# Transposes on 64 rows of the array in a fused attention and two-layer MLP kernel

### What does this kernel compute?

```python
# x (2, 4096, 192), weight_gen (2, 4096, 8, 7); all float32
w = exp(weight_gen - max over the 7 taps);  w = w / (sum over the taps + 1e-9)
x_pad = 6 zero rows ahead of each batch's x
att[b, s, h, :] = sum over k of w[b, s, h, k] * x_pad[b, s + k, h, :]     # 8 heads of 24 columns
a = att.reshape(8192, 192)
h = maximum(a @ moe_w_in, 0)                 # (192, 2048)
y = (h * h) @ moe_w_out                      # (2048, 192)
h2 = y @ moe2_w_in                           # (192, 2048)
out = (h2 * clip(h2 + 3, 0, 6) / 6) @ moe2_w_out
```

### What was edited?

Each transpose now takes 64 rows of the array. Input rows 0 to 63 are turned into PSUM bank 0 and rows 64 to 127 into bank 1. The attention block needs 16 transposes instead of 8 (the second set, for features 64 to 191, fills all 128 partitions, of which the upper 64 are used), the output 12 instead of 8. The output's last 64 features are laid out for it on 128 partitions by two additions of 256 columns instead of one of 512. The copies that read the turned data follow the new order: `copy_out` has two instructions instead of one, the others read and write with permuted columns. Waits for the turns' inputs stand ahead of `second_body` instead of behind it, and the last chunk is stored with one transfer instead of two.

```diff
@@ -229,6 +229,16 @@
             return (slice(0, J), slice(0, N)) if half is None else (
                 slice(half * JHALF, (half + 1) * JHALF), slice(half * HALF, (half + 1) * HALF))
 
+        def by_rows(tokens, half=None):
+
+            rows, _ = whole(half)
+            return tokens.rearrange("p (j h q) -> p h j q", j=J, h=2)[:, :, rows, :]
+
+        def turned(ps, part, half=None):
+
+            rows, _ = whole(half)
+            return ps[part * REST:, :, part * HALF:(part + 1) * HALF].rearrange("p h (j q) -> p h j q", j=J)[:, :, rows, :]
+
         def gated_value(g):
 
             if isinstance(g, int) and g < GATED.stop:
...
@@ -307,12 +317,9 @@
                 load_chunk(i + 2)
             for c in range(CHUNKS - 4, CHUNKS - 1):
                 store_chunk(c)
-            for half, copied in enumerate([(out_copied, CHUNKS), (out_scaled, 1)]):
-                sp.wait_ge(*copied)
-                at = (2 * (CHUNKS - 1) + half) * (J // 2 * D)
-                sp.dma_start(out_rows[:, at:at + J // 2 * D],
-                             out_sb[:, half].rearrange("p b d -> p (b d)")).then_inc(out_stored, 16)
-            sp.wait_ge(out_stored, 16 * (CHUNKS + 1))
+            sp.wait_ge(out_scaled, 1)
+            store_chunk(CHUNKS - 1)
+            sp.wait_ge(out_stored, 16 * CHUNKS)
 
 
         @block.gpsimd
...
@@ -375,10 +382,10 @@
                 _, cols = whole(half)
                 n = c + 2 if half is None else 2 * c + half
                 act.wait_ge(att_turned, n + 1)
-                act.activation(dst[:, 0, cols], ps[:, 0, cols], ACT.Copy).then_inc(x1_hi, 1)
-                act.activation(dst[0:REST, 2, cols], ps[0:REST, 1, cols], ACT.Copy).then_inc(x1_hi, 1)
+                act.activation(by_rows(dst[:, 0], half), turned(ps, 0, half), ACT.Copy).then_inc(x1_hi, 1)
+                act.activation(by_rows(dst[REST:P, 3], half), turned(ps, 1, half), ACT.Copy).then_inc(x1_hi, 1)
                 act.wait_ge(x1_hi, 2 * n + 2)
-                act.activation(dst[REST:P, 3, cols], dst[0:REST, 2, cols].bitcast(fp32), ACT.Copy).then_inc(x1_dup, 1)
+                act.activation(dst[0:REST, 2, cols], dst[REST:P, 3, cols].bitcast(fp32), ACT.Copy).then_inc(x1_dup, 1)
 
             def copy_y(c, steps, ps):
 
...
@@ -407,12 +414,23 @@
                     act.wait_ge(mm2_done, steps + 1)
                 act.activation(o_cross[:, :], ps[REST:P, 1, :], ACT.Copy).then_inc(o_copied, 1)
 
-            def copy_out(c, banks=2):
+            def copy_out(c):
 
                 act.wait_ge(out_turned, c + 1)
                 if not isinstance(c, int) or c >= 1:
                     act.wait_ge(out_stored, 16 * c)
-                act.activation(out_sb[:, 0:banks].rearrange("p a b d -> p a (b d)"), y2_ps[:, 0:banks, 0:J // 2 * D],
+                act.activation(out_sb[:, :, :, 0:P].rearrange("p a b (h q) -> p h (a b) q", h=2),
+                               y2_ps[:, :, 0:HALF].rearrange("p h (j q) -> p h j q", j=J), ACT.Copy, scale=1.0 / 6.0)
+                act.activation(out_sb[:, :, :, P:D], y2_ps[:, :, HALF:2 * D].rearrange("p a (b q) -> p a b q", b=JHALF),
+                               ACT.Copy, scale=1.0 / 6.0).then_inc(out_copied, 1)
+
+            def copy_lower_out(c):
+
+                act.wait_ge(out_turned, c + 1)
+                act.wait_ge(out_stored, 16 * c)
+                act.activation(out_sb[:, :, :, 0:REST].rearrange("p a b q -> p (a b) q"),
+                               y2_ps[:, 0, 0:HALF].rearrange("p (j q) -> p j q", j=J), ACT.Copy, scale=1.0 / 6.0)
+                act.activation(out_sb[:, 0, :, P:D], y2_ps[:, 0, HALF:2 * D].rearrange("p (b q) -> p b q", b=JHALF),
                                ACT.Copy, scale=1.0 / 6.0).then_inc(out_copied, 1)
 
             def iteration(i, prep, last):
...
@@ -563,14 +581,12 @@
                 ins.then_inc(piece_lo, 1)
 
             def split_x1_lo(c, dst, ps, half=None):
-                _, cols = whole(half)
                 before = 2 * c + 4 if half is None else 4 * c + 2 * half
-                dve.wait_ge(x1_hi, before + 1)
-                dve.tensor_tensor(dst[:, 1, cols], ps[:, 0, cols], dst[:, 0, cols].bitcast(fp32),
+                dve.wait_ge(x1_hi, before + 2)
+                dve.tensor_tensor(by_rows(dst[:, 1], half), turned(ps, 0, half), by_rows(dst[:, 0].bitcast(fp32), half),
                                   ALU.subtract).then_inc(x1_lo, 1)
-                dve.wait_ge(x1_hi, before + 2)
-                dve.tensor_tensor(dst[REST:P, 2, cols], ps[0:REST, 1, cols], dst[0:REST, 2, cols].bitcast(fp32),
-                                  ALU.subtract).then_inc(x1_lo, 1)
+                dve.tensor_tensor(by_rows(dst[REST:P, 2], half), turned(ps, 1, half),
+                                  by_rows(dst[REST:P, 3].bitcast(fp32), half), ALU.subtract).then_inc(x1_lo, 1)
 
             def gate(g, layer, slot, width=N):
 
...
@@ -605,7 +621,8 @@
 
             def add_o(c, ps):
                 dve.wait_ge(o_copied, 2 * c + 2)
-                dve.tensor_tensor(o_rest[:, :], ps[0:REST, 1, :], o_cross[:, :], ALU.add).then_inc(o_added, 1)
+                dve.tensor_tensor(o_rest[0:REST, :], ps[0:REST, 1, 0:HALF], o_cross[:, 0:HALF], ALU.add)
+                dve.tensor_tensor(o_rest[REST:P, :], ps[0:REST, 1, HALF:N], o_cross[:, HALF:N], ALU.add).then_inc(o_added, 1)
 
             def iteration(i, prep, last):
                 g0 = first_step(i) if isinstance(i, int) else dve.snap(i * (2 * STEPS) + STEPS)
...
@@ -732,8 +749,10 @@
             add_o(CHUNKS - 1, y1_ps)
             dve.wait_ge(out_turned, CHUNKS)
             dve.wait_ge(out_stored, 16 * (CHUNKS - 1))
-            dve.tensor_scalar(out_sb[:, 1].rearrange("p b d -> p (b d)"), y2_ps[:, 1, 0:J // 2 * D], 1.0 / 6.0, None,
-                              ALU.mult).then_inc(out_scaled, 1)
+            dve.tensor_scalar(out_sb[:, :, :, REST:P].rearrange("p a b q -> p (a b) q"),
+                              y2_ps[:, 1, 0:HALF].rearrange("p (j q) -> p j q", j=J), 1.0 / 6.0, None, ALU.mult)
+            dve.tensor_scalar(out_sb[:, 1, :, P:D], y2_ps[:, 1, HALF:2 * D].rearrange("p (b q) -> p b q", b=JHALF), 1.0 / 6.0,
+                              None, ALU.mult).then_inc(out_scaled, 1)
 
 
         @block.tensor
...
@@ -868,27 +887,27 @@
 
             def turn_att(c, ps, half=None):
 
-                pe.wait_ge(prep_done, prep_value(c, f"add{TAPS - 1}", half or 0))
                 toks, _ = whole(half)
                 for j in range(toks.start, toks.stop):
-                    cols = slice(j * P, (j + 1) * P)
-                    pe.transpose(ps[:, 0, cols], acc[:, j * D:j * D + P], ident[:, :])
-                    ins = pe.transpose(ps[0:REST, 1, cols], acc[:, j * D + P:(j + 1) * D], ident[:, :])
+                    for part in range(2):
+                        out = slice(part * HALF + j * REST, part * HALF + (j + 1) * REST)
+                        src = acc[:, j * D + part * REST:j * D + part * REST + P]
+                        for bank, r in enumerate(ROWS_OF):
+                            ins = pe.transpose(ps[:, bank, out], src[r, :], ident[r, r], tile_position=(r.start, 0))
                 ins.then_inc(att_turned, 1)
 
-            def turn_out(c):
-
-                if isinstance(c, int) and c == CHUNKS - 1:
-                    pe.wait_ge(o_copied, 2 * c + 1)
-                else:
+            def turn_out(c, final=0):
+
+                for j in range(J):
+                    for bank, r in enumerate(ROWS_OF):
+                        pe.transpose(y2_ps[:, bank, j * REST:(j + 1) * REST], o_main[r, j * P:(j + 1) * P], ident[r, r],
+                                     tile_position=(r.start, 0))
+                if final:
                     pe.wait_ge(o_added, c + 1)
-                for j in range(J):
-                    pe.transpose(y2_ps[:, j // 2, (j % 2) * D:(j % 2) * D + P], o_main[:, j * P:(j + 1) * P], ident[:, :])
-                if isinstance(c, int) and c == CHUNKS - 1:
-                    pe.wait_ge(o_added, c + 1)
-                for j in range(J):
-                    ins = pe.transpose(y2_ps[:, j // 2, (j % 2) * D + P:(j % 2 + 1) * D], o_rest[:, j * P:(j + 1) * P],
-                                       ident[0:REST, 0:REST])
+                for j in range(JHALF):
+                    for bank, r in enumerate(ROWS_OF):
+                        ins = pe.transpose(y2_ps[:, bank, HALF + j * REST:HALF + (j + 1) * REST], o_rest[r, j * P:(j + 1) * P],
+                                           ident[r, r], tile_position=(r.start, 0))
                 ins.then_inc(out_turned, 1)
 
             def iteration(i, prep, last):
...
@@ -913,11 +932,15 @@
                     first_body(g0 + s, inn, out_of(s - LAG - 1), s >= STEPS + 2 or s < 2)
                     if s == STEPS + LAG:
                         pe.wait_ge(out_copied, i - 1)
+                    if s == 5:
+                        pe.wait_ge(o_added, i - 1)
```

(20 more changed lines are left out.)

### What did one profiled run look like?

One profiled execution on the slowest core, in us unless ns is written; L12 is line 12 of the kernel. 1 busy time (PEld: TensorE's weight loads), 2 busy tenths in 40 slices (PEclk: granted clock), 3 DMA queues, 4 the chain that ended last, 5 costly groups with the idle time before them and its releaser, 6 DMA issues.

```text
span 1200.7 us, 25920 instructions
## 1 busy us (share of the span) xinstructions
PE 1184.8 (99%) x10616; PEld 1063.3 (89%) x10616; DVE 895.6 (75%) x981; ACT 682.7 (57%) x786; POOL 3.7 (0%) x11
## 2 busy tenths in 40 slices
PE   7999999999999999999999999999999999999998
PEld 6999898898988979899898988989889798998997
DVE  7888687786867778687786867868677786875564
ACT  5877645556555555555556455565555556555554
POOL 1000000000000000000000000000000000000000
PEclk9999999999999999999999999999999999999999
DMA  7211000010000001000010000100000010000000
GB/s 206 79 61 51 1 19 34 11 39 0 17 33 17 33 0 49 1 17 33 0 50 0 17 33 13 37 0 17 33 17 33 0 49 1 13 0 1 14 1 28
DMA packets 12960, 31.65 MB, mean 26 GB/s; under 512 B 1156, under 2 KB 7938, under 8 KB 12928
## 3 DMA queue, kind: packets, MB, share of 16 engines
q1 hardware_dynamic: 12928, 31.19, 8.1%
HBM read 24.89 MB, written 6.29 MB: 26 GB/s over the span
## 4 chain that ended last, share of the span: by engine, by line
PE 96%; DVE 2%; DMA 1%; ACT 0%; issue 0%; SPq 0%; DVEq 0%; ACTq 0%
PE h_ps L771 43%; PE y_ps L782 30%; PE y_ps L791 19%; PE h_ps L932 1%; PE y_ps L875 1%; PE y_ps L886 1%; PE y_ps L876 1%; DMA stage<-in_moe_w_out_dram 0%; PE y_ps L890 0%; DVE hid_lo L591 0%; DMA outs<-in_x_dram 0%; DVE acc L509 0%; DVE prod L531 0%; ACT hid L355 0%; DVE hid L580 0%
## 5 line engine op out<-in xcount | busy, mean ns | idle before, releaser
L771 PE MATMUL h_ps<-xt,win 64*128 64x512 f32 (+1 forms) x4860 | 1062.7, 379 | 0.0
L771 PEld LDWEIGHTS h_ps<-xt,win 64*128 64x128 f32 x4860 | 827.4, 185 | 46.9
L782 PE MATMUL y_ps<-hid_hi,wout 64*128 64x512 f32 (+1 forms) x2160 | 565.2, 381 | 0.7 <-DVE xt L572 0.7
L591 DVE TENSOR_TENSOR hid_lo<-hid,hid_hi 128x1024 fp32r<-128x1024 f32 (+1 forms) x270 | 313.0, 1159 | 193.4 <-ACT hid_hi L371 185.5
L371 ACT ACTIVATE hid_hi<-hid 128x1024 fp32r<-128x1024 f32 (+1 forms) x244 | 256.3, 1050 | 328.0 <-DVE hid L582 143.9
L782 PEld LDWEIGHTS y_ps<-hid_hi,wout 64*128 64x128 f32 x2160 | 384.3, 185 | 25.1 <-issue 3.4
L791 PE MATMUL y_ps<-hid_lo,wout 64*128 64x512 f32 (+1 forms) x1080 | 328.0, 383 | 0.0
L782 PE MATMUL y_ps<-hid_lo,wout 64*128 64x512 f32 (+1 forms) x1080 | 322.6, 378 | 2.2 <-DVE hid_lo L591 2.0
L791 PE MATMUL y_ps<-hid_hi,wout 64*128 64x512 f32 (+1 forms) x1080 | 322.3, 378 | 0.0
L782 PEld LDWEIGHTS y_ps<-hid_lo,wout 64*128 64x128 f32 x1080 | 195.2, 185 | 13.7 <-DVE hid_lo L591 2.8
L791 PEld LDWEIGHTS y_ps<-hid_hi,wout 64*128 64x128 f32 x1080 | 195.4, 185 | 9.8
(11 more groups left out here) (67 smaller groups left out, 368.7 us busy)
## 6 DMA issues: line engine op xcount, KB each, us to landing
xwin<-in_x_dram SPq DMA_DIRECT2D x14, 960.0 KB
out_dram<-outs SPq DMA_DIRECT2D x15, 384.0 KB, 2.5
stage<-in_moe_w_out_dram SPq DMA_DIRECT2D x8, 384.0 KB, 5.6
stage<-in_moe_w_in_dram SPq DMA_DIRECT2D x4, 512.0 KB, 5.3
stage<-in_moe_w_in_dram SPq DMA_DIRECT2D x8, 256.0 KB, 5.0
wraw<-in_weight_gen_dram SPq DMA_DIRECT2D x16, 112.0 KB, 2.3
xwin<-in_x_dram SPq DMA_DIRECT2D x1, 768.0 KB
outs<-in_x_dram SPq DMA_DIRECT2D x2, 283.5 KB
```

Of the source, the lines that this page charges most:

```text
L591: dve.tensor_tensor(lo, hid[:, slot, :, 0:width], hi.bitcast(fp32), ALU.subtract).then_inc(lo_done, 1)
L771: return pe.matmul(h_ps[:, s % 2, t, 0:tokens.stop - tokens.start], win[layer][r, wn, cols], src[r, xn, tokens], start=bool(rows) and n in ...
L782: return pe.matmul(ps[:, 0, tokens], wout[layer][r, tile, w_cols], src, start=bool(rows) and s == 0 and n == 0, stop=not rows and s == STE ...
```

### How long did it take before?

| | before |
|---|---|
| time, median of 3 runs (lowest, highest) | 1205.93 us (1202.89, 1206.04) |
| time of the profiled execution | 1202.53 us |
| its span | 1200.7 us |
| TensorE matmuls busy | 1184.8 us, 99% |
| TensorE weight loads busy | 1063.3 us, 89% |
| VectorE busy | 895.6 us, 75% |
| ScalarE busy | 682.7 us, 57% |
| mean granted TensorE clock | 0.999 |
| share of TensorE in the chain that ended last | 96% |

### What was expected?

The prediction took TensorE, busy 99% of the span, as the bound. Saving 0.75 us in each of 16 chunks made 12 us, with nothing else giving much: 1194 us, range 1187 to 1203.

### Faster or slower?

Faster: a run takes 1.2% less time than it did.

| | before | after |
|---|---|---|
| time, median | 1204.68 us (1202.89 to 1206.04, 4 runs) | 1190.49 us (1188.50 to 1192.89, 4 runs) |
| ratio | | 0.9881, 95% interval 0.9859 to 0.9904 |
| time of the profiled execution | 1202.53 us | 1188.50 us |
| its span | 1200.7 us | 1186.7 us |
| instructions on TensorE | 10616 | 10808 |

What follows compares the result with a forecast made beforehand.

Steps and rivals of the forecast that it cites:

- TensorE bounds the kernel: Where the change acts, TensorE is busy 99% of the span, streaming matmuls on 64 rows, one pair every 0.23 us.
- The turns cost 2.1 us a chunk, 1.2 and 0.9: Time TensorE's stream loses to transposes before the change: 1.2 us at the attention block, 0.9 us at the output, per chunk.
- Between 0.4 us (issue-bound) and 1.0 us (overlapping at 0.08 us a pair) saved in a chunk, taken as 0.75: Saving on TensorE: 14 overlapping pairs take 1.1 us, or 28 transposes issued 0.06 us apart take 1.7 us.
- The array needn't empty for transposes on 64 rows: At the transposes on TensorE, emptying of the array around them goes if small ones overlap; part of about 1.0 us saved.
- The end loses 0.5 us: At the kernel's end, two more small VectorE operations and one joint store lose about 0.5 us.
- 12 us in all, from 0.75 x 16: Total saving over the kernel: 0.75 us in each of 16 chunks, 12 us.
- The way to the slower side: Small transposes on TensorE don't overlap: 28 at 0.11 us take 3.1 us, ending near 1221 us; chance of slower 0.07.
- The moved waits bring nothing: Waits moved ahead of second_body are for work done steps earlier, so they give nothing much.

### Why was the prediction right, and where it was off?

The kernel before spends about 2.2 us of each chunk of 72.87 us (512 tokens) on sixteen transposes of up to 128 rows, in two groups of eight called turns, which interrupt TensorE's stream of matmuls on 64 rows. The change makes 28 transposes on 64 rows of them, and the kernel went from 1204.68 to 1190.49 us (ratio 0.9881, 0.9859 to 0.9904); a chunk became 1.10 us shorter. The main cause is that transposes on the lower and on the upper rows of the array run at the same time: with all 28 put on the lower rows, same number, size and banks and the data of the upper rows left out, the time was 1204.33 us, 0.9994 of the kernel before (0.9982 to 1.0006), the whole gain gone. The second cause is that the stream no longer has to stop for a change between 64 and 128 rows: with one transpose on 128 rows put ahead of each turn, the changed kernel took 1200.80 us.

How these two share the gain is read from the turns themselves, on the lower half of the array, from the last matmul of the stream ahead of a turn to the second one behind it. In the kernel before the two turns of a chunk took 706.04 - 704.37 = 1.67 and 669.52 - 668.02 = 1.50 us, by starts in its trace, of which this is the last:

```profile
669.52 0.39 PE L782 MATMUL y_ps<-hid_hi,wout 64*128 64x512 f32 x1
```

In the changed kernel they took 1.01 and 0.88, so 1.28 us less. Making every transpose twice added 1.56 us to the turns of the kernel before and 0.87 to those of the changed one: 0.7 of the 1.28 comes from the pace of the transposes, and the other 0.6 is entry and exit. The run with a transpose on 128 rows ahead of each turn agrees: two turns became about 0.8 us longer, less 0.22 for the pace of the two added transposes, so 0.6. The stream between the turns gave a part back: its two stretches a chunk took 34.85 us each before and 34.92 and 34.96 after, 0.18 us more, which leaves the 1.10. No profile shows TensorE waiting there; why it runs slower isn't shown. The two aren't independent: with the stop gone but the halves not overlapping, small transposes are no better than large ones, as the run on the lower rows alone shows.

Step by step:

- **TensorE bounds the kernel, and what the turns save there comes off the time.** Right. No other engine came into its way: between 400 and 1100 us neither profile shows TensorE waiting for one, twelve chunks gave 13.2 us, and the span fell by 14.0 although ScalarE and VectorE have a few small instructions more.
- **The turns cost 2.1 us a chunk, 1.2 and 0.9.** Borne out: 1.56 us by pace, as every transpose made twice added, the rest entry and exit. The 0.9 was read on the upper half, which had its pace back at 669.39; the lower half had it at 669.52, so 1.0 there. Of the 0.32 us between the last matmul start and the first transpose 0.23 is the stream's own pace; most of the cost of entry and exit lies behind the first transpose.
- **Between 0.4 us (issue-bound) and 1.0 us (overlapping at 0.08 us a pair) saved in a chunk, taken as 0.75.** The term that was mis-sized, by taking a middle where the traces then showed one case: 1.10 us. The pairs overlap, and at about 0.06 us each instead of 0.08. Issue at 0.06 us apiece doesn't occur: sixteen of them start within about 0.55 us.
- **The array needn't empty for transposes on 64 rows.** Right: the first small transpose starts 0.23 us after the last matmul start of its half, the stream's own pace. The Trainium skill, TensorEngine Tiling (Array Packing), section Key Properties, says that changing the tiling mode drains TensorE while different tiles work independently of each other. The traces fit both, and give the first a price here of 0.25 to 0.3 us for going to 128 rows and back. That the array is empty in between they don't show: the transpose on 128 rows at 704.68 us starts ahead of the modelled end, 704.76, of the matmul before it.
- **The end loses 0.5 us.** Measured 0.2 us (5.5 to 5.7 us from the last output-sum matmul to the end).
- **12 us in all, from 0.75 x 16, against 14.2.** That the total came nearer than its main term is luck: 16 chunks at 1.10 us would be 17.6, and start-up, which the sum passed over, hid part of that. Both profiled executions reach the second turn_out at 231.1 us, though the changed kernel had by then made several turns the cheaper way. It ran the microseconds after 15 at a lower granted clock. The columns are the stretch, its length, each engine's busy time, then the granted clock; first the kernel before, then the changed one:

```profile
15.00:20.00 5.00, 3.62 (x30) 3.21 (x29) 4.84 (x10) 3.50 (x7) 0.00 (x0) 1.00 1.02 237
```

```profile
15.00:20.00 5.00, 3.00 (x20) 2.86 (x21) 4.76 (x10) 2.86 (x5) 0.00 (x0) 0.72 1.05 202
```

  From 17.5 to 20.5 us the granted clock was 0.50, the lower of its two levels (1.2 GHz), and the twenty matmuls that ran there took 4.01 us, where the kernel before took 2.64 for them at 1.00. First the kernel before, then the changed one:

```profile
17.07 2.64 PE L761 MATMUL h_ps<-xt,win 128*128 128x256 f32 x20 [1.38 <-DVE xt L572]
```

```profile
17.47 4.01 PE L780 MATMUL h_ps<-xt,win 128*128 128x256 f32 x20 [1.80 <-DVE xt L588]
```

  The small transposes aren't needed for it, nor the moved waits. With only the waits moved, the old transposes ran at 0.77 in the same stretch and reached that turn_out at 234.07 us, 3 us later than the profiled kernel before; with the waits in place and the old transposes made twice it was 0.76. In the profiled kernel before, TensorE's warm-up matmuls lasted up to the first turn (5.56 to 15.24 us). In these two executions and in that of the changed kernel they began at 4.1 to 4.4 us and took 8.3 to 8.5 instead of 9.7, and a pause of 2.5 to 2.8 us followed. Executions of one kernel differ in this way too: those with a mean granted clock of 0.994 took 1207.3 to 1208.4 us in the kernel before and 1189.9 and 1192.9 in the changed one, some 16 us apart.
- **The way to the slower side, small transposes that don't overlap at 0.11 us each, 1221 us.** It didn't come about. Even without overlap, on one half alone, they start about 0.06 us apart and the kernel takes 1204.33 us, level with the kernel before.
- **The moved waits bring nothing.** Right: alone they gave 1205.60 against 1205.69 us.

### What carries over to other kernels?

Where a stream runs on parts of the array, even a few instructions on all of it cost more than their own time: measure from the last matmul of the stream ahead of them to the second one behind them, take off the stream's own pace, and give them the stream's form. Splitting pays only if the parts work at once; on one half alone the same instructions gained nothing. Here each half writes a bank of its own; no run had both halves write one bank. To divide a cost into pace and entry, make the work twice in place: the second set shows the pace. Look at the stretches between as well, as not all of a longer period need lie in what was doubled.

### What did the runs show of the hardware?

- A change from 64 rows to 128 and back costs about 0.25 us by the length of a chunk, measured with one transpose put in twice a chunk (0.71 us, less 2 x 0.11), and 0.3 by the turns alone.
- A small transpose on the lower rows and one on the upper rows together cost about 0.06 us, as much as one alone on one half (fourteen in 1.03 us, the last of which 0.22).
- Order in the program between the two halves hardly mattered: with the lower transposes of a group ahead of its upper ones the kernel took 1191.55 us, the alternating ones 1190.49, and a chunk 71.80 and 71.77. One half can run on ahead of the other: a matmul that stands behind all sixteen in the program started at 627.73 us, ahead of a last group of three transposes at 627.79. The Trainium skill, TensorE: Matmul & The Clock Gate, Part 3, has matmuls start strictly in program order; in this trace they don't across halves, and the measurement decides.
- The halves of the changed kernel run staggered (by 0.12 us ahead of its turn_att); an instruction on 128 rows sets them to the same instant, from which they can drift apart again. Staggered or not, they stream a pair about every 0.23 us, though the stretches between the turns took 34.85 us each in the kernel before and up to 34.96 in the changed one.
